# A three-part kernel on one core: loads put in order of need, routing counts as 128x128 products, and row products beside the last logits

## Chip, cores and metric

The kernel runs on one core of one Trainium2 chip. The metric is the device time of one execution in microseconds. Engines are called TensorE (PE, with its weight loads PEld), VectorE (DVE), ScalarE (ACT), GpSimd (POOL) and SyncE (SP). An engine that issues DMAs has a queue of its own (SPq, ACTq, POOLq in the rows).

## What is computed

```
# 1. gated linear attention, q k v f: [4, 8, 768, 48]
f = 1 / (1 + exp(-f_logit))
for t in range(S):
    state = f[:, :, t, :, None] * state + einsum('bhd,bhe->bhde', k[:, :, t], v[:, :, t])
    y[:, :, t] = einsum('bhd,bhde->bhe', q[:, :, t], state)
# 2. dense layer on x = y as [3072, 384]; w_in [384, 2048], w_out [2048, 384]
h = x @ w_in;  g = maximum(h, 0) + log1p(exp(-abs(h)));  x = g @ w_out
# 3. eight experts, capacity 3072 / 8 = 384 tokens each, w1 [8, 384, 1024], w2 [8, 1024, 384]
logits = x @ w_gate                     # [3072, 8]
# all (token, expert) pairs in falling order of their logit: a token takes an
# expert if it has none yet and the expert has room
out[mask_e] = maximum(x[mask_e] @ w1[e], 0) @ w2[e]
```

## The kernel before

Everything is written engine by engine: each engine runs one list of instructions in order, and semaphores tie the lists together. Work on attention is cut into 8 steps (half a sequence of one batch, 384 tokens) of 4 units (a pair of heads). Unit `u` has pieces: the clamp and logarithms of the forget gate (`lim`, `log`), running sums and their differences (on TensorE `Da`, `Db`, `Dc` for units 0 to 3; for later units VectorE's scan and differences, `R1` to `R4`, called 15, 25, 35 for unit 5), exponentials on ScalarE (`Xa`, `Xb`, `Xc`; `X2`, `X3`, `X4`), products with k and q (`Wa`, `Wb`, `Wc` on VectorE for units 0 to 3, on GpSimd for the later ones), turned keys `T`, chunk states `KV`, scores `S`, outputs `Y`.

**First stage.** Units 0 to 3 run alone, in three lists written out by hand: `TENSOR_EARLY`, `SCALAR_EARLY` and `VECTOR_EARLY`. The preparation of units 4 and 5 is woven into them. All loads and the stores of finished features (`store_features`, into the transposed tile `xT`) are issued by SP in program order; each may wait, and then all behind it wait. Only the second half of unit 3's store is issued by ScalarE. The weights `wi` and `wo` come in halves of 1.5 MB, `woT` is 3 MB and serves only the product of the gate matrix with `w_out` (`gate_product`), so that logits come out of the dense layer as eight more columns. `stage`, the tile that holds a unit's output until it is stored, has two slots, so ScalarE's eviction of unit `u` waits for the store of `u - 2` (L855).

**Dense layer.** Slots `n` from 0 to 129. Slot `n` computes hidden tile `n` of 128 features for 384 tokens (`hidden`, L1402: three matmuls, each two passes of 128x384), ScalarE and VectorE turn it into `g`, and two slots later `project` (L1417) adds it to three banks of rows. Pieces of the next step's units lie between them. In the last step (slots 112 on) `project` is put off: `last_logits` alone gives the logits, so that routing can begin, and the 48 row products (`last_rows`, L1449) are done beside the first routing.

**Routing and experts.** The greedy assignment is done expert by expert, in eight calls of `route`. VectorE computes each token's best free expert (L1107 to L1113) and compares its value with 63 thresholds (`above`, L1128). TensorE counts per expert: 24 matmuls with 8 columns of `best` as weights (L1501, result in 8 partitions), VectorE sets `flag` in 8 partitions (L1132), TensorE spreads it (L1504, 8 rows deep), and VectorE narrows the thresholds. Five such rounds, then `sums` (L1506, 8 wide, and L1507), ties (L1510, L1511) and the list of tokens (`onelow`, L1201; 24 matmuls, L1517; read by ScalarE, L899). These are 14 points `point(kn, j)`, and between them TensorE does a fixed number of products of the expert before: `BESIDE` gives the numbers, `UP_DOWN` their order: nine transposes of the gathered rows (`T`, L1528, into the banks that hold the result of the expert before until L920 has read it), evicted in three copies (L904), then up products (L1538, 24) and down products (L1547, 24). Of the first routing the products beside are `last_rows`, by `ROWS_FIRST` and `ROWS_BESIDE`. GpSimd gathers rows from `x2_dram` (L764) and weights (L773), and scatters results (L783). The first gather waits for the last rows' store (L546).

The lines in the rows: L457 loads f, L468 k and q, L434 stores features, L985 reads scores, L1329 computes them, L1349 and L1366 outputs, L1432 last logits, L1441 their sum, L813 takes the absolute value of a hidden tile.

## Time and profile before

| | |
|---|---|
| median of three runs | 1062.89 us (1062.75 to 1063.04) |
| the profiled execution, its own time | 1059.64 us |
| its span | 1057.5 us |
| TensorE busy | 999.0 us (94%), 9422 matmul records |
| VectorE, ScalarE, GpSimd busy | 539.7, 458.1, 287.5 us |
| moved by DMA | 74.46 MB, 70 GB/s in the mean |
| first `hidden` starts | 64.65 us |
| first count of the first routing | 676.33 us |
| an expert with the next routing beside it | 41.8 us |

The span is cut into 40 slices on the page, 26.4 us each; TensorE's digits are 6, 5, 7 in the first three, then 9 until slice 27 (about 710 us), where a 7 and an 8 stand. DMA is at 5, 9 and 3 tenths in the first three. A busy share is a mean over a stretch: a stage with a chain that passes from engine to engine shows as several engines half busy.

### The profile page before, as it was taken

What the parts mean: (1) busy time and instruction counts of PE and PEld (TensorE: products, weight loads), DVE (VectorE), ACT (ScalarE), POOL (GpSimd) and SP (SyncE); (2) the same over time, 40 slices, a digit from 0 to 9 for tenths busy, and PEclk for the clock granted to TensorE, in tenths of its full rate; (3) what the DMA queues carried; (4) which work ended last, traced back from release to release, by engine and by line L of the source; (5) the groups of instructions that cost most, each with busy time, mean ns of one, the idle gap of its engine ahead of it and who ended that gap; (6) DMA issues with size and microseconds to landing.
All of it is one profiled execution on the core that took longest, in us unless ns stands there. A gap on an engine that the chain in (4) does not pass through costs nothing.

```text
span 1057.5 us, 23141 instructions
## 1 busy us (share of the span) xinstructions
PE 999.0 (94%) x9422; PEld 598.6 (57%) x9422; DVE 539.7 (51%) x1283; ACT 458.1 (43%) x1078; POOL 287.5 (27%) x279
## 2 busy tenths in 40 slices
PE   6579999999999999999999999878999999999996
PEld 5546655655656655655655654445555555555553
DVE  7465454544544554554554322474665665756600
ACT  6266466566666666656656546101111111111120
POOL 1065233433533433523433200010302112113021
PEclk9689999999999999999999999997999999999999
DMA  5931211111111111111111000022413304314220
GB/s 156 334 91 31 57 35 52 52 35 48 56 35 48 56 33 48 59 30 48 60 30 35 12 30 0 8 77 81 152 64 114 142 23 165 128 38 164 90 75 23
DMA packets 51306, 74.46 MB, mean 70 GB/s; under 512 B 27009, under 2 KB 45569, under 8 KB 48769
## 3 DMA queue, kind: packets, MB, share of 16 engines
q1 hardware_dynamic: 45344, 38.27, 12.4%
q0 software_dynamic: 5376, 34.61, 8.9%
q8 instruction: 75, 1.23, 0.5%
q14 instruction: 31, 0.25, 0.1%
q10 hardware_dynamic: 480, 0.11, 0.1%
HBM read 58.80 MB, written 9.44 MB: 65 GB/s over the span
## 4 chain that ended last, share of the span: by engine, by line
PE 90%; ACT 3%; DVE 2%; DMA 2%; issue 1%; SPq 1%; POOL 0%; ACTq 0%; POOLq 0%; DVEq 0%
PE banks L1402 24%; PE banks L1417 22%; PE banks L1538 13%; PE banks L1547 11%; PE banks L1449 3%; PE banks L1329 3%; PE banks L1501 3%; PE banks L1349 2%; PE banks L1324 2%; PE banks L1366 1%; PE banks L1559 1%; PE banks L1307 1%; DMA xT<-work 1%; ACT work L904 1%; PE banks L1294 1%
## 5 line engine op out<-in xcount | busy, mean ns | idle before, releaser
L1402 PE MATMUL banks<-xT,wi 128*128 128x384 f32 x768 | 274.1, 495 | 2.4 <-DVE g L1003 1.2
L1417 PE MATMUL banks<-wo,g 128*128 128x392 f32 x672 | 245.4, 501 | 0.0
L704 POOL TENSOR_TENSOR work<-work 128x384 f32<-128x384 f32 x112 | 131.4, 1193 | 250.1 <-ACT work L620 239.2
L1402 PEld LDWEIGHTS banks<-xT,wi 128*128 128x128 f32 x768 | 140.3, 190 | 96.2 <-DVE work L1003 5.9
L1417 PEld LDWEIGHTS banks<-wo,g 128*128 128x128 f32 x672 | 121.2, 190 | 74.0
L1538 PE MATMUL banks<-work 128*128 128x384 f32 x384 | 148.3, 513 | 5.4 <-ACT work L904 5.4
L813 ACT ACTIVATE sp<-banks 128x384 f32<-128x384 f32 x128 | 62.8, 491 | 201.5 <-PE banks L1402 201.5
L1003 DVE SCALAR_TENSOR_TENSOR g<-banks,sp 128x384 f32<-128x384 f32 x112 | 62.1, 554 | 145.0 <-ACT sp L817 145.0
L1547 PE MATMUL banks<-work 128*128 128x384 f32 x336 | 119.8, 492 | 0.0
L909 ACT ACTIVATE work<-banks 128x384 f32<-128x384 f32 x64 | 31.4, 491 | 201.9 <-PE banks L1538 201.9
L710 POOL TENSOR_TENSOR work<-work 128x384 f32<-128x384 f32 x84 | 84.7, 1022 | 125.7 <-ACT work L627 125.7
L1538 PEld LDWEIGHTS banks<-work 128*128 128x128 f32 x384 | 68.4, 193 | 43.3 <-ACT work L904 7.5
L569 DVE TENSOR_TENSOR work<-work 128x384 f32<-128x384 f32 x140 | 86.2, 647 | 3.5 <-ACT work L620 3.5
L1547 PEld LDWEIGHTS banks<-work 128*128 128x128 f32 x336 | 62.2, 190 | 39.4
L817 ACT ACTIVATE sp<-sp 128x384 f32<-128x384 f32 x128 | 66.9, 523 | 4.1
L815 ACT ACTIVATE sp<-sp 128x384 f32<-128x384 f32 x128 | 66.9, 523 | 4.0
L773 POOL DMA_INDIRECT work<-in_w,widx x16 | 15.8, 988 | 187.9 <-DVE widx L1159 185.5
L591 DVE TENSOR_TENSOR_SCAN work<-chunkstart,work 128x384 f32<-128x384 f32 x28 | 28.4, 1014 | 61.4 <-ACT work L678 61.4
L968 DVE TENSOR_TENSOR_SCAN work<-work 112x336 f32<-112x336 f32 x32 | 40.7, 1272 | 34.6 <-ACT work L846 34.6
L1128 DVE TENSOR_TENSOR work<-weff,cand 128x1512 bf16<-128x1512 f32 x32 | 55.1, 1723 | 0.0
L994 DVE COPY_PREDICATED work<-levmask,banks 128x96 f32<-128x96 uint32 x192 | 50.5, 263 | 6.6
L620 ACT ACTIVATE work<-work 128x384 f32<-128x384 f32 x112 | 51.7, 509 | 4.3 <-DVE work L569 4.3
(164 smaller groups left out, 1023.6 us busy)
## 6 DMA issues: line engine op xcount, KB each, us to landing
work<-in_f SPq DMA_DIRECT2D x64, 72.0 KB, 2.1
work<-in_k SPq DMA_DIRECT2D x64, 72.0 KB, 2.0
work<-in_q SPq DMA_DIRECT2D x64, 72.0 KB, 2.0
work<-in_v SPq DMA_DIRECT2D x32, 144.0 KB, 2.1
x_rows<-x2s SPq DMA_DIRECT2D x7, 576.0 KB, 3.3
xT<-work SPq DMA_DIRECT2D x94, 36.0 KB, 1.9
wi<-in_w_in SPq DMA_DIRECT2D x2, 1536.0 KB, 10.7
work<-in_w_outT SPq DMA_DIRECT2D x1, 3072.0 KB, 16.3
```

The costliest lines, as they stand in the source:

```text
L569: nc.vector.tensor_tensor(by_group(diff[:, m % 3, :], n), view, view[:, :, ref:ref + 1].broadcast_to([P, TOK // n, n]), ALU.subtract).then ...
L704: ops.tensor_tensor(dst[rows, z, :], src[rows, s, :], expo[rows, (7 * u + e) % EXPO, :], ALU.mult).then_inc(done, 1)
L710: ops.tensor_tensor(lev[rows, z, j, :].rearrange(halves, h=2, n=n), halves_of(s, n)[rows], expo[rows, (7 * u + j + 3) % EXPO, :].rearrange ...
L813: nc.scalar.activation(sp[:, m, :], h_ps[:, m, 0:TOK], ACT.Abs).then_inc(s_abs, 1)
L815: nc.scalar.activation(sp[:, m, :], sp[:, m, :], ACT.Exp, scale=-1.0).then_inc(s_ex, 1)
L817: nc.scalar.activation(sp[:, m, :], sp[:, m, :], ACT.Ln, bias=1.0).then_inc(s_ln, 1)
L1003: nc.vector.scalar_tensor_tensor(out=g_last[:, ft, :] if late else g[:, n % 4, :], in0=h_ps[:, n % 2, 0:TOK], scalar=0.0, in1=sp[:, n % 2, :],
L1128: ready(V.tensor_tensor(above, weff[:, :].rearrange("p (c o) -> p c o", o=1).broadcast_to([P, NC, TMAX]), tried.rearrange("p (o t) -> p o ...
L1402: last = nc.tensor.matmul(h_ps[:, n % 2, 0:TOK], wi[:, kk, ft * P:(ft + 1) * P], xT[:, t % 2, kk, :], start=(kk == 0), stop=(kk == KT - 1))
L1417: last = nc.tensor.matmul(x2_ps[:, m, 0:OW], g[:, n % 4, m * P:(m + 1) * P], wo[:, ft, :], start=(ft == 0), stop=(ft == FT - 1))
L1538: last = nc.tensor.matmul(h_ps[:, a % 2, 0:CAP], w1_sb[:, par, n, a * P:(a + 1) * P], xgT[:, n, :], start=(n == 0), stop=(n == KT - 1))
L1547: last = nc.tensor.matmul(x2_ps[:, n, 0:DM], hid[:, a, n * P:(n + 1) * P], w2_sb[:, par, a, :], start=(a == 0), stop=(a == FT2 - 1))
```

## The change

1. **Loads.** `wi` half 0, `woT` and `wo` half 0 are issued by ScalarE at three places of its list; SP issues the loads of units 3 to 7 and the stores of units 0 to 3 in a new order, and the second halves of `wi` and `wo` and the routing constants behind them.
2. **Order of the first stage.** `T3` stands ahead of `KV2`; `KV3 S3` ahead of `Y2 Y3`; preparation of units 4 and 5 stands behind unit 3's scores.
3. **Full form.** `best`, `flag` and `sums` get tiles of 128 columns or zeroed rows, so that the counts, the flag's product and the first of the sums' two products are 128x128. Rows of the result beyond 8 aren't used.
4. **Rows beside logits.** 3 row products go ahead of the last logits, 2 ahead of the sum of quarters, 7 ahead of the first count (before: 12 there).
5. **First routing.** Maxima, first choices and magnitude of the 21 earlier token tiles, and the routing constants, are computed beside the last hidden tiles; the first routing works with unscaled logits and scales only the maxima.
6. **List.** `onelow` is written in two halves; for expert 0 the list's matmuls start behind the first.
7. **Products.** Up products wait for their own copy of the turned rows, not for all three. Expert 0's transposes go tile by tile as each gather lands; for the later experts three of nine transposes stand ahead of the flag's product.

```diff
-BESIDE = [0, KT * ST + 2] + [1, 4] * (ROUNDS - 2) + [1, 5] + [3, 3, 8]
+BESIDE = [ST, KT * ST - ST + 2] + [1, 4] * (ROUNDS - 2) + [1, 5] + [3, 3, 8]
-ROWS_FIRST = 12
+ROWS_FIRST = (3, 2, 7)
 TENSOR_EARLY = order("""
-    ... Dc2 S1 Da3 Y1 Db3 KV2 Dc3 S2 Y2 T3 S3 KV3 Y3 gate0""")
+    ... Dc2 S1 Da3 Y1 Db3 T3 KV2 Dc3 S2 KV3 S3 Y2 Y3 gate0""")
 SCALAR_EARLY = order("""
-    log0 Xa0 Xb0 T0 log1 Xc0 Xa1 KV0 Xb1 log2 Xc1 Xa2 Y0 T1 KV1 Xb2 log3 Xc2 log4 T2 Xa3 Y1 KV2 Xb3 Xc3
-    Y2 X24 log5 T3 X34 KV3 X44 Y3 X25 X35""")
+    log0 wi0 Xa0 Xb0 T0 log1 Xc0 Xa1 KV0 Xb1 log2 Xc1 woT0 Xa2 Y0 T1 KV1 Xb2 log3 Xc2 wo0 T2 Xa3 Y1 T3 KV2 Xb3
+    Xc3 KV3 log4 Y2 Y3 X24 X34 X44 log5 X25 X35""")
 VECTOR_EARLY = order("""
-    ... lim4 Wa2 KV1 Wb2 S1 R14 Wc2 Wa3 R24 KV2 S2 Wb3 Wc3 lim5 R34 S3 R44 KV3 R15 gate0 R25 R35""")
+    ... lim4 Wa2 KV1 Wb2 S1 Wc2 Wa3 KV2 Wb3 S2 Wc3 KV3 S3 R14 R24 R34 R44 lim5 R15 gate0 R25 R35""")
-        best = sb("best", [P, NC, E], BF16)
+        best_wide = sb("best_wide", [P, (NC - 1) * E + P], BF16)
+        best = best_wide[:, 0:NC * E].rearrange("p (c e) -> p c e", e=E)
-        sums = sb("sums", [P, 2 * E], BF16)
+        sums = sb("sums", [P, P], BF16)
 # SP's queue
-            load_wi(0)
             ... wg
-            ... woT
+            load_v(3)
             load_kq(4)
-            load_v(3)
+            store_features(0)
             load_f(5)
-            load_wo(0)
-            load_v(4)
-            load_wi(1)
             load_kq(5)
-            for u in range(UNITS):
-                store_features(u)
-                if u == 1:
-                    load_v(5)
-                    load_wo(1)
-                    ... con
-                if 6 <= u + 4 < UNITS:
+            store_features(1)
+            load_v(4)
+            store_features(2)
+            load_v(5)
+            load_f(6)
+            load_kq(6)
+            store_features(3)
+            load_v(6)
+            load_f(7)
+            load_wi(nc.sync, 1)
+            load_wo(nc.sync, 1)
+            ... con
+            load_kq(7)
+            load_v(7)
+            for u in range(PAIRS, UNITS):
+                store_features(u)
+                if u + 4 < UNITS:
                     ... load_f, load_kq, load_v of u + 4
 # VectorE, last hidden tiles
+                if n == LAST - 11:
+                    routing_constants()
+                elif n == LAST - 9:
+                    dve.wait_ge(s_x2ev, STEPS - 1)
+                    link(magnitude(earlier, big[:, 1:2]))
+                elif n == LAST - 7:
+                    best_of(earlier)
+                elif n == LAST - 5:
+                    first_of(earlier)
 # TensorE
-    last = nc.tensor.matmul(ring[0:E, 0, 0:TMAX], best[:, c, :], above[:, c, 0:TMAX],
+    last = nc.tensor.matmul(ring[:, 0, 0:TMAX], best_wide[:, c * E:c * E + P], above[:, c, 0:TMAX],
-    last = nc.tensor.matmul(ring[:, 1, 0:TMAX], ones_b[0:E, :], flag[0:E, 0:TMAX], start=True, stop=True)
+    last = nc.tensor.matmul(ring[:, 1, 0:TMAX], ones_b[:, :], flag[:, 0:TMAX], start=True, stop=True)
-    nc.tensor.matmul(ring[0:E, 2, 2 * E:2 * E + 1], sums[:, 0:E], ones_b[:, 0:1], start=True, stop=True)
+    nc.tensor.matmul(ring[:, 2, 2 * E:2 * E + 1], sums[:, :], ones_b[:, 0:1], start=True, stop=True)
-                            pe.wait_ge(s_xgT, (kn + 1) * KT)
+                    if a == 0:
+                        pe.wait_ge(s_xgT, kn * KT + n + 1)
+                beside_ = BESIDE if kn else [0, BESIDE[0] + BESIDE[1]] + BESIDE[2:]
```

## Rows read from the trace of the kernel before

**Rows 1.** Busy time by stretch: length, engines (busy, instructions), clock, DMA share, GB/s.
```profile
30.00:40.00 10.00, 7.64 (x170) 6.52 (x162) 7.02 (x17) 4.42 (x13) 0.00 (x0) 0.56 1.04 339
40.00:50.00 10.00, 4.34 (x115) 3.53 (x115) 4.79 (x14) 0.00 (x0) 0.00 (x0) 0.61 1.11 320
```

**Rows 2.** Instructions by time, first stage: start, length, engine, line, operation [idle before].
```profile
29.63 0.36 DVE L985 TENSOR_TENSOR work<-banks,leafmask 128x192 f32<-128x192 f32 x1 [3.15 <-PE banks L1329]
...
39.11 7.81 SPq L434 DMA_DIRECT2D xT<-work  x10
...
41.79 1.82 PE L1329 MATMUL banks<-work 48*64 48x32 f32 x68 [2.41 <-issue]
...
51.20 0.55 ACT L855 ACTIVATE work<-banks 112x192 f32<-112x192 f32 x2 [11.25 <-DMA xT<-work]
51.56 3.82 SPq L434 DMA_DIRECT2D xT<-work  x6
...
57.20 0.89 SPq L468 DMA_DIRECT2D work<-in_k  x2
...
61.26 1.91 SPq L434 DMA_DIRECT2D xT<-work  x2
...
64.65 2.17 PE L1402 MATMUL banks<-xT,wi 128*128 128x384 f32 x6 [0.21 <-DMA xT<-work]
```

**Rows 3.** Instructions by time, from the last logits to expert 0's first up product.
```profile
664.08 0.83 PE L1432 MATMUL banks<-work,wo 128*8 128x384 f32 x8 [2.28 <-DVE work L1003]
...
666.70 9.70 PE L1449 MATMUL banks<-wo,work 128*128 128x384 f32 x24 [0.28 <-ACT logits L887]
...
672.15 1.73 DVE L1128 TENSOR_TENSOR work<-weff,con 128x1512 bf16<-128x1512 f32 x1
...
676.33 0.92 PE L1501 MATMUL banks<-work,best 128*8 128x63 bf16 x24
...
711.76 0.95 POOL L764 DMA_INDIRECT work<-x_rows,idx  x1 [7.58 <-DMA x_rows<-x2s]
...
717.83 2.18 PE L1528 MATMUL banks<-ident,work 128*128 128x128 f32 x9 [2.03 <-DMA work<-x_rows,idx]
...
720.59 2.92 PE L1538 MATMUL banks<-work 128*128 128x384 f32 x4 [0.58 <-ACT work L904]
```

**Rows 4.** Instructions by time, one expert with the next routing beside it.
```profile
844.59 0.92 PE L1501 MATMUL banks<-work,best 128*8 128x63 bf16 x24
844.70 1.13 ACT L920 ACTIVATE work<-banks 128x1152 f32<-128x1152 f32 x1 [5.31 <-PE banks L1547]
...
845.88 0.20 PE L1504 MATMUL banks<-flag,ones_b 8*128 8x63 bf16 x1 [0.37 <-ACT work L920]
...
847.89 1.56 PE L1538 MATMUL banks<-work 128*128 128x384 f32 x4 [0.69 <-ACT work L904]
...
849.38 0.92 PE L1501 MATMUL banks<-work,best 128*8 128x63 bf16 x24
...
850.23 0.91 PE L1538 MATMUL banks<-work 128*128 128x384 f32 x2
...
851.07 0.20 PE L1504 MATMUL banks<-flag,ones_b 8*128 8x63 bf16 x1
...
854.14 0.92 PE L1501 MATMUL banks<-work,best 128*8 128x63 bf16 x24
...
869.85 1.45 PE L1538 MATMUL banks<-work 128*128 128x384 f32 x4
...
871.14 0.18 PE L1510 MATMUL banks<-tie,upto_b 128*128 128x24 bf16 x1
...
878.51 0.75 PE L1517 MATMUL banks<-where,work 128*128 128x3 f16 x24
...
879.12 1.54 PE L1538 MATMUL banks<-work 128*128 128x384 f32 x4
```

**Rows 5.** Groups by line and form, 760 to 1010 us: count, busy us, mean ns, idle.
```profile
L1517 PEld LDWEIGHTS banks<-where,work 128*128 128x128 f16 x144 | 4.5, 96 | 2.1 <-issue 1.3
```

More of the change, by code:

```diff
@@ L409, in build @@
         s_xg = [sem(f"s_xg{i}") for i in range(2)]
+        s_xg_first = [sem(f"s_xg_first{m}") for m in range(ST)]
         s_w1 = [sem(f"s_w1{i}") for i in range(2)]
@@ L748, in _ @@
             nc.gpsimd.memset(run[:, :], 0.0).then_inc(s_set, 1)
+            nc.gpsimd.memset(best_wide[:, NC * E:], 0.0).then_inc(s_set, 1)
+            nc.gpsimd.memset(flag[:, :], 0.0).then_inc(s_set, 1)
+            nc.gpsimd.memset(sums[:, :], 0.0).then_inc(s_set, 1)
             pool.sem_inc(s_stored, 1)
@@ L869, in _ @@
                         features_out(act, u, 1)
+                elif name == "wi":
+                    load_wi(nc.scalar, 0)
+                elif name == "woT":
+                    act.dma_start(woT, w_outT.rearrange("(k p) f -> p k f", p=P)).then_inc(s_woT, 16)
+                elif name == "wo":
+                    load_wo(nc.scalar, 0)
                 elif name == "log":
@@ L1021, in gate_columns, with note, link, of_token @@
                 ).then_inc(s_gatec, 1)
+            steps_done = [0]
+            def note(ins):
+                ins.then_inc(s_chain, 1)
+                steps_done[0] += 1
+            def link(ins):
+                note(ins)
+                dve.wait_ge(s_chain, steps_done[0])
+            def of_token(ap, cs):
+                return ap[:, cs].rearrange("p (c o) -> p c o", o=1).broadcast_to([P, cs.stop - cs.start, E])
+            def of_expert(ap, cs):
+                return ap.rearrange("p (o e) -> p o e", o=1).broadcast_to([P, cs.stop - cs.start, E])
+            def best_of(cs):
+                V = nc.vector
+                link(V.tensor_reduce(top[:, cs], logits[:, cs, :], AX.X, ALU.max))
+                link(V.tensor_tensor(t3b[:, cs, :], logits[:, cs, :], of_token(top, cs), ALU.is_ge))
+                link(V.tensor_tensor(t3[:, cs, :], t3b[:, cs, :], of_expert(rev, cs), ALU.mult))
+            def first_of(cs):
+                V = nc.vector
+                link(V.tensor_reduce(bstar[:, cs], t3[:, cs, :], AX.X, ALU.max))
+                note(V.tensor_tensor(best[:, cs, :], of_expert(rev, cs), of_token(bstar, cs), ALU.is_equal))
+            def magnitude(cs, out):
+                link(nc.vector.scalar_tensor_tensor(out=t3[:, cs, :], in0=logits[:, cs, :], scalar=-1.0,
+                                                    in1=logits[:, cs, :], op0=ALU.mult, op1=ALU.max))
+                return nc.vector.tensor_reduce(out, t3[:, cs, :], AX.XY, ALU.max)
+            earlier, later = slice(0, NC - TT), slice(NC - TT, NC)
+            def routing_constants():
+                dve.wait_ge(s_set, 8)
+                dve.wait_ge(s_con, 16)
+                note(nc.vector.tensor_copy(ones_b[:, :], ones))
+                note(nc.vector.tensor_scalar(tokno[:, :], colno, part, -float(N // 2), ALU.add, ALU.add))
+                note(nc.vector.tensor_scalar(nremT[:, 0:1], part[0:E, :], -1.0, float(E), ALU.mult, ALU.add))
+                note(nc.vector.tensor_copy(nremT[:, 1:2], nrem[0:E, 0:1]))
+                note(nc.vector.tensor_copy(upto_b[:, :], upto))
             for name, u in VECTOR_EARLY:
@@ L1085, in _ @@
[L1085 to L1092 removed]
+            link(nc.vector.tensor_scalar(weff[:, :], top[:, :], big_all[:, 2:3], None, ALU.mult))
             def route(kn, slot):
                 def chain(ins):
[L1099 removed]
+                    link(ins)
@@ L1516, in point @@
                     for c in range(NC):
+                        if kn == 0 and c == 0:
+                            pe.wait_ge(s_half, 1)
+                        elif kn == 0 and c == NC // 2:
+                            pe.wait_ge(s_rd, LIST + 1)
                         last = nc.tensor.matmul(ring[:, 2, 288:288 + ST], onelow[:, c, :], where[:, c, :],
@@ L1523, in product @@
                 kind, a, n = UP_DOWN[m]
+                if kind == "T" and kn == 0:
+                    a, n = n, a
                 if kind == "T":
+                    if kn == 0:
+                        if a == 0:
+                            pe.wait_ge(s_xg_first[n], 16)
+                    elif (a, n) == (0, 0):
+                        pe.wait_ge(s_xg[par], (half + par) * 48)
                     if (a, n) == (0, 0):
-                        pe.wait_ge(s_xg[par], (half + 1) * 48)
                         pe.wait_ge(s_y, kn + 1)
```

117 lines of the change are left out of this document (53 added, 64 removed).

## The prediction

> **What bounds the kernel now.** I read the busy shares of short stretches first, then the time-ordered view of the stretches in which TensorE is not full, the chain that ended last there, and the groups of instructions for the price of one weight load. TensorE is busy in all of the time from 84 us to 610 us, and the change touches nothing there, so what is won ahead of that stretch moves it forward as it is. Three places are left.
>
> (1) The first 65 us. From 30 to 50 us the DMA engines are full (share over 1.0) and TensorE is busy for 7.6 and 4.3 of 10 us, at 0.56 and 0.61 of its clock [rows 1]; the page's DMA line has the same from 26 to 53 us. All weights (9.4 MB) and all inputs go through SP's one queue in program order. ScalarE's eviction of unit 2 waited 11.25 us for the store of unit 0's features: SP issued that store at 39.11 only, behind the loads of unit 5, and it landed behind the weights. The first `hidden` starts at 64.65, 3.4 us after SP began the last store at 61.26 [rows 2]. (2) From the last logits to expert 0's products, 664 to 724 us. The first count starts at 676.33, because 12 row products (24 passes) stand ahead of it and run 9.70 us, part of it after idle time of 2.28 us; VectorE had its comparison ready at 672.15 + 1.73 = 673.88. The gathers start at 711.76, 7.58 us waited for the last store of rows; expert 0's first up product starts at 720.59, 2.76 us after its first transpose [rows 3]. (3) Seven rounds of routing beside an expert, 41.8 us each. Within a round VectorE's chain and TensorE's pieces alternate [rows 4].
>
> **Counts in full form.** A pass of 128x384 takes 0.323 us in a row of them: four from 869.85 end at 871.14 = 1.29, and the count there, all 128x128, starts at once. Two from 850.23 end at 850.88, but the 8-row product starts at 851.07: 0.19 us lost where the form changes. The same happens ahead of each 8-wide count, and about 0.1 behind it [rows 4]. 24 counts take 0.85 us with that exit, some 31 ns each. In full form I take 24 x 31 = 0.75 us, no exit and no entry. The bounds of one matmul of 128x128 with 63 columns: 25 ns from the list product (24 from 878.51 to 879.12, 128x128 with 3 columns) and 96 ns if each load (mean 96 ns) stood by itself [rows 4, 5]. I take the lower end because the f16 load is of the same size and is covered there, so it should be beside 63 columns too.
>
> What of it reaches the end: from one count group to the next it is 854.14 - 849.38 = 4.76 us. That is 0.85 + 0.84 to the flag's product at 851.07, and 3.07 until VectorE's comparison is back. The 3.07 stays (VectorE's chain; TensorE has 8 passes = 2.58 us in it). The first part becomes 0.75 + 0.65 + 0.02 = 1.42 for 1.69: 0.27 won; the flag is ready 1.29 after the group's start, so it does not cut in. Four such pieces a routing are 1.1 us, and the sums' product (also 8 wide) 0.05.
>
> **Three transposes ahead of the flag's product.** They wait for `ysb` of the expert before. Today the eviction starts at 844.70, takes 1.13, and the flag's product starts at 845.88, 1.49 us after the last down pass ended (the entry of 0.2 is in it). After: 1.49 + 3 x 0.125 + 0.02 = 1.88, so VectorE gets its answer 0.39 later; from there 2.94 us to the next count instead of 3.50, since the up product no longer waits for all three copies (0.69 idle at 847.89 now falls away, VectorE is late next). 4.82 against 4.99 us: 0.17 won [rows 4]. Sum of a routing beside an expert: 1.1 + 0.05 + 0.17 = 1.35; six of them 8.1, and 1.2 for the one beside expert 0: **9.3 us**. The rest of such a turn (list product to next count, 22 passes) is TensorE's own and stays; the list in two halves adds one short VectorE instruction with 0.5 us of slack. The last expert's up products start after the first copy, not the third: **0.7 us**.
>
> **From the logits to expert 0.** Three row products (1.94 us) go into the 2.28 us idle ahead of 664.08: cover enough. Two more (1.3 us) stand ahead of the sum of quarters, which started 0.8 us after the last logits' pass: the logits come 0.5 us later. Seven are left ahead of the count: 14 x 0.323 = 4.52. VectorE's chain is shorter than that: the earlier 21 tiles' magnitude, maxima and first choices now stand beside the last hidden tiles, where VectorE idles 1.4 to 2.3 us between its instructions of 0.56 us and each added piece is 0.7 to 1.2 us (cost 0; at most 0.3 if one piece is late). First count at 667.25 + 4.5 = 671.8 for 676.33: 4.5 won if the clock stays full, 2.8 if it falls as now. I take 4.5, because the idle time ahead of it is filled. The full form gives another 1.5 in this routing. So last store and list come 6.0 earlier; both are needed for the gathers, and today they end within 0.4 us of each other, so neither half alone pays. The two halves of the last list product only save 0.3 on the list's side, and the store then is last. The transposes per gathered tile and the up product per copy turn 2.76 us into about 0.95: 1.8 more. The issues of the three gathers stay [rows 3]. Sum **7.8 us**; bounds 5.5 and 9.5.
>
> **The first stage.** Moved DMAs: `wi` half 0, `woT` and `wo` half 0 to ScalarE's queue, behind `log0`, `Xc1` and `Xc2`; three issues at SP's 0.45 to 0.95 us apiece [rows 2], so at most 3 us on ScalarE, which is no longer last in this stretch once its 11.25 us wait is gone. No row shows weights on that queue. Bound below: small loads land in the 2 us of the last store's (3.4 less its issue of 1.4). Bound above: they wait as the 9.6 us store did. I take 3 to 4 us, since they no longer stand behind 1.5 MB in one ring, and they are asked for one unit ahead. Store 0 now goes out after `kq4` (about 24 us), so ScalarE's 11.25 us goes. What is late next is TensorE's order itself. VectorE takes unit 1's scores at 29.63, behind a TensorE stall of 2 us for which the trace names no releaser, with the DMA full; `woT` will still be in flight then. I take 28.8 (27.6 to 29.6). Today unit 2's scores are on TensorE at 41.79 + 1.82, 14 us later, with stalls of 1.4 (at 32.5) and 2.4 us (at 39.4) in between. Without them it is 10.2; between 8.4 at full clock and 10.8 at half I take 9.8, so t = 38.6. Unit 3's scores now follow at t + 4.3 and both evictions at t + 7.9 and t + 10.1. SP's queue is the new wait: store 2 (six issues, 3.8 us), then `v5`, `f6` and `kq6` (seven issues of 0.45, 3.2 us) stand ahead of store 3, which so starts at t + 14.9 (7.9 + 3.8 + 3.2) although its data is there at t + 10.1; 3.4 more to the first hidden: t + 18.3 = 56.9 for 64.65 [rows 2]. 7.75 won. Preparation of units 4 and 5, moved behind, runs on ScalarE and GpSimd in just that wait (4.6 + 3.9 us on ScalarE), so ScalarE reaches the first hidden tile about 2.6 us after it starts, not 3.8: 1.2 more. Sum **9 us**; bounds 5 and 12.5. If SP did not wait, the moved preparation would come out from under its cover and cost some 2.6 us, and the first stage would still gain 12.
>
> **Sum.** 9 + 7.8 + 9.3 + 0.7 = 26.8 us. The profiled execution took 1059.64 us (span 1057.5, 2.14 around it), so 1032.8; the median of the runs is 1062.89, 3.25 above it, and with the same offset the forecast is **1036 us**.
>
> **Rivals.** A: the first stage keeps its stalls. With `woT` and `wo` now on a ring beside SP's, the small loads and TensorE's own stalls stay as they are, and only the 11.25 us wait moves to SP's queue. For it: the same bytes, the DMA full at 20 to 34 us all the same. Against: 4.6 MB of the second halves leave that stretch. Gain 2 in place of 9: 1043.
>
> B, **slower than before**: the full-form weight load is not covered. Each count's matmul then takes the 96 ns of its load instead of 31; 24 x 5 x 8 = 960 matmuls x 65 ns = 62 us: 1098. It decides from 28 ns added to each matmul (26.8 us / 960). Against it stands the list product at 25 ns apiece with the same load [rows 4, 5]. In between, load and columns one behind the other (25 + 26 = 51 ns): 20 ns x 960 = 19 us, 1055.
> The Trainium skill, page "TensorE: Matmul & The Clock Gate", section "LDWEIGHTS (loading the stationary operand)", lets a load take columns / 1.2 ns, 107 ns for 128 columns and 7 for 8; an estimate by that figure is 76 ns x 960 = 73 us more, 1109 us. The trace disagrees for 16-bit loads, at 25 ns a pair.
>
> C: the first stage runs at full clock and SP's queue is no wait, because unit 2's features are stored well before unit 3's: first hidden at 52, gain 14: 1031.
>
> **How the numbers follow.** Forecast 0.63, A 0.14, B 0.03 at the full price and 0.07 at 51 ns, C 0.10, other delays 0.03. The range 1025 to 1048 holds the forecast with its bounds (9.3 may be 6 to 11.5), A and C. About 0.2% (2 us) is what a measurement of this kernel can tell from no change. Faster by more: 0.94 (all but B's full price and a stall that eats everything); within: 0.02; slower: 0.04.
>
> **What would show it.** In the profile after: the count's group of 24 in 0.75 us and the passes before it ending without 0.2 us; period of two experts' first counts 40.4 for 41.8; flag's product 1.9 us after the last down pass; first count of the first routing near 671.8 - 9 = 663; gathers 15 us earlier than 711.76 (9 + 6.0); first `hidden` near 57, with SP's last store of the first stage starting late behind `kq6`. Wrong if the counts' matmuls start over 35 ns apart, if the first hidden is over 60 us or under 53, or if TensorE waits for VectorE in the last hidden tiles.

## The result and the profile after

| | before | after |
|---|---|---|
| median | 1062.82 us (1062.22 to 1063.04) | 1049.66 us (1047.98 to 1051.47) |
| the profiled execution, its own time | 1059.64 us | 1049.29 us |
| its span | 1057.5 us | 1047.5 us |
| first `hidden` | 64.65 us | 67.95 us |
| first `project` | 74.94 us | 80.67 us |
| last logits' pass | 664.08 us | 669.88 us |
| an expert with the next routing beside it | 41.80 us | 40.77 us |

The ratio is 0.9877, with a 95% interval from 0.986 to 0.9895. So 13.2 us are won and not 26.8, and 1049.7 lies just outside the range of 1025 to 1048. The profiled execution of before was a quick one of its kernel: between the two spans there are 10.0 us.

The first stage ends 5.7 us later than before where 9 us were to be won; all 5.7 are there already at the first `project`, and the last logits have the same distance (5.8). Behind them 15.8 us come back, where 17.8 were forecast. These two sums give the span's 10.0.

The stretches of the first stage, after (length, TensorE's products, its loads, VectorE, ScalarE, GpSimd with counts, granted clock, DMA share, GB/s). The third and fourth stand against [rows 1]:

```profile
10.00:20.00 10.00, 3.91 (x97) 3.12 (x97) 4.49 (x10) 4.90 (x14) 0.00 (x0) 0.84 0.96 258
20.00:30.00 10.00, 9.56 (x274) 8.38 (x274) 7.00 (x21) 5.34 (x14) 0.00 (x0) 0.82 0.44 142
30.00:40.00 10.00, 5.36 (x189) 4.31 (x181) 7.67 (x20) 4.97 (x14) 0.00 (x0) 1.00 1.05 352
40.00:50.00 10.00, 7.06 (x221) 6.02 (x221) 4.01 (x12) 3.72 (x12) 0.00 (x0) 0.83 0.54 137
...
60.00:70.00 10.00, 4.98 (x27) 1.79 (x20) 5.62 (x7) 5.28 (x15) 7.75 (x7) 0.84 0.50 124
```

There are two new holes: TensorE is busy for 3.91 us between 10 and 20 us, where the DMA engines are now nearly full, and for 4.98 us from 60 to 70. By time, as in [rows 2]:

```profile
6.29 0.41 ACTq L447 DMA_DIRECT2D wi<-in_w_in  x1
...
19.17 0.82 PE L1301 MATMUL banks<-ident,work 112*128 112x112 f32 x3 [6.01 <-DMA work<-in_f]
...
40.93 0.76 PE L1427 MATMUL banks<-work 64*48 64x64 f32 x17 [2.95 <-issue]
...
57.29 4.39 SPq L442 DMA_DIRECT2D xT<-work  x6
...
59.45 0.55 ACT L870 ACTIVATE work<-banks 112x192 f32<-112x192 f32 x2 [1.97 <-PE banks L1427]
...
62.25 3.61 POOL L715 TENSOR_TENSOR work<-work 128x384 f32<-128x384 f32 x3 [57.41 <-ACT work L631]
...
64.27 0.89 SPq L484 DMA_DIRECT2D work<-in_q  x2
65.21 1.27 SPq L442 DMA_DIRECT2D xT<-work  x2
...
67.95 3.85 PE L1463 MATMUL banks<-xT,wi 128*128 128x384 f32 x6 [5.02 <-DMA xT<-work]
...
72.07 2.10 PE L1463 MATMUL banks<-xT,wi 128*128 128x384 f32 x6
...
76.40 2.20 PE L1463 MATMUL banks<-xT,wi 128*128 128x384 f32 x6 [1.94 <-DVE g L1024]
...
80.67 1.58 PE L1478 MATMUL banks<-wo,g 128*128 128x392 f32 x4
```

The half of `wi` (1.5 MB) on ScalarE's queue at 6.29 makes TensorE wait 6.01 us for unit 2's forget-gate load, two transfers of 72 KB. Unit 3 is evicted at 60.0, but SP issues its store at 65.21, behind `kq6`. Then the first tile runs at half clock (3.85 us for six passes that take 2.10 next; 0.52 granted from 68 to 71.5 us), GpSimd begins the preparation at 62.25, and `project` follows the first `hidden` by 12.7 us, where it was 10.3.

The first routing and its gathers, against [rows 3]:

```profile
673.05 4.78 PE L1510 MATMUL banks<-wo,work 128*128 128x384 f32 x14 [0.28 <-ACT logits L908]
677.67 0.92 PE L1565 MATMUL banks<-work,best_wide 128*128 128x63 bf16 x24
...
712.10 0.95 POOL L778 DMA_INDIRECT work<-x_rows,idx  x1 [7.72 <-DMA x_rows<-x2s]
...
719.83 0.90 PE L1602 MATMUL banks<-ident,work 128*128 128x128 f32 x3 [2.15 <-DMA work<-x_rows,idx]
720.98 2.66 PE L1613 MATMUL banks<-work 128*128 128x384 f32 x4 [0.24 <-ACT work L925]
```

Measured from the last logits, the count comes 4.5 us earlier, the gathers 5.5 and the first up product 5.4: what is won at the gathers stays, and nothing is added behind them in this execution, because the third gathered tile, issued at 715.00, only lands at 719.8, 4.8 us later, where it was 3.1 before (714.73 and 717.83).

One expert with the routing beside it, against [rows 4]:

```profile
841.01 0.92 PE L1565 MATMUL banks<-work,best_wide 128*128 128x63 bf16 x24
841.21 1.13 ACT L941 ACTIVATE work<-banks 128x1152 f32<-128x1152 f32 x1 [5.31 <-PE banks L1622]
841.97 0.27 DVE L1195 TENSOR_SCALAR flag<-banks,nremT 8x63 bf16<-8x63 f32 x1 [5.15 <-PE banks L1565]
842.49 0.52 PE L1602 MATMUL banks<-ident,work 128*128 128x128 f32 x3 [0.56 <-ACT work L941]
842.84 0.19 PE L1568 MATMUL banks<-flag,ones_b 128*128 128x63 bf16 x1
...
845.78 0.92 PE L1565 MATMUL banks<-work,best_wide 128*128 128x63 bf16 x24 [0.58 <-DVE work L1191]
...
850.33 0.92 PE L1565 MATMUL banks<-work,best_wide 128*128 128x63 bf16 x24 [0.21 <-DVE work L1191]
```

Group to group is 4.55 us for 4.76. But the first group to the second is 4.77, as before (4.79), and flag's product starts 1.83 us behind its group though the flag is ready at 842.24. The loads of the counts, by form, from 760 to 1010 us:

```profile
L1565 PEld LDWEIGHTS banks<-work,best_wide 128*128 128x128 bf16 x705 | 24.6, 98 | 23.1 <-issue 22.4
```

### The profile page after: what moved, and what is told of

It is laid out like the page before. It is cut to its first block, busy times and chain, and to the rows that moved or that the text cites. A ratio compares the mean times of both kernels' runs of the same rounds, so it can differ in the third digit from the quotient of the medians.

```text
span 1047.5 us, 23160 instructions
## 1 busy us (share of the span) xinstructions
PE 982.1 (94%) x9422; PEld 594.4 (57%) x9422; DVE 541.8 (52%) x1297; ACT 458.1 (44%) x1078; POOL 292.1 (28%) x282
## 4 chain that ended last, share of the span: by engine, by line
PE 80%; DVE 12%; ACT 2%; issue 2%; DMA 1%; SPq 1%; POOL 1%; ACTq 0%; POOLq 0%; DVEq 0%
PE banks L1463 24%; PE banks L1478 22%; PE banks L1622 8%; PE banks L1613 7%; DVE work L1191 5%; PE banks L1390 3%; PE banks L1565 3%; PE banks L1410 2%; PE banks L1510 2%; PE banks L1385 2%; PE banks L1427 2%; PE banks L1634 1%; PE banks L1368 1%; PE banks L1355 1%; DVE junk L1196 1%
## 5 line engine op out<-in xcount | busy, mean ns | idle before, releaser
L828 ACT ACTIVATE sp<-banks 128x384 f32<-128x384 f32 x128 | 62.8, 491 | 201.9 <-PE banks L1463 201.9
L1613 PE MATMUL banks<-work 128*128 128x384 f32 x384 | 142.2, 504 | 0.3 <-ACT work L925 0.2
L1622 PE MATMUL banks<-work 128*128 128x384 f32 x336 | 119.6, 491 | 0.0
L930 ACT ACTIVATE work<-banks 128x384 f32<-128x384 f32 x64 | 31.4, 491 | 191.2 <-PE banks L1613 191.2
L788 POOL DMA_INDIRECT work<-in_w,widx x16 | 15.8, 989 | 171.7 <-DVE widx L1222 169.2
L602 DVE TENSOR_TENSOR_SCAN work<-chunkstart,work 128x384 f32<-128x384 f32 x28 | 28.2, 1008 | 63.4 <-ACT work L689 63.4
```

The source lines that it names most:

```text
L828: nc.scalar.activation(sp[:, m, :], h_ps[:, m, 0:TOK], ACT.Abs).then_inc(s_abs, 1)
L1613: last = nc.tensor.matmul(h_ps[:, a % 2, 0:CAP], w1_sb[:, par, n, a * P:(a + 1) * P], xgT[:, n, :], start=(n == 0), stop=(n == KT - 1))
L1622: last = nc.tensor.matmul(x2_ps[:, n, 0:DM], hid[:, a, n * P:(n + 1) * P], w2_sb[:, par, a, :], start=(a == 0), stop=(a == FT2 - 1))
```

## The experiments

Each time is a median of four; all stand against runs of the kernel before on the same chip (medians 1060.8 to 1062.4). S0 to S3 are the times at which VectorE takes the scores of units 0 to 3: before 17.5, 29.6, 43.7, 54.8; after 24.2, 35.2, 47.8, 53.5.

**1. Which part brings what.** `late_parts_only` has the loads and the three lists of before and all the rest of the change. `full_form_only` is the kernel before with the wide `best`, `flag` and `sums` alone.

```diff
# late_parts_only, on the changed kernel
-    ... T3 KV2 Dc3 S2 KV3 S3 Y2 Y3 gate0        (and the other two lists, SP's loads)
+    ... KV2 Dc3 S2 Y2 T3 S3 KV3 Y3 gate0        (as before)
# full_form_only, on the kernel before
-    matmul(ring[0:E, 0, 0:TMAX], best[:, c, :], ...)
+    matmul(ring[:, 0, 0:TMAX], best_wide[:, c * E:c * E + P], ...)
```

> The kernel before with everything of the change except the first stage: loads and the three hand-written lists are as before, all routing, row product and transpose edits are in. Theory (late parts gain 15.8 us, the first stage lost 5.7): 1062.9 - 15.8 = 1047 us, faster than the changed kernel by 2 to 3 us or more (its median lost some 13 in all), first hidden at 64.65. Rival (the first stage's edits are neutral, and the later stretch differs for another reason): 1050 us or more.

> The kernel before with one edit: counts, flag's product and sums' product as 128x128. Theory (no loss where the form changes): round 4.54 for 4.76 us, an expert's turn shorter by 1.4 us (4 times 0.22, 0.2 at either end of the first count, 0.1 at the sums), eight routings: 10 to 11 us, 1052 us. Rival (weight loads of 128 columns uncovered): over 1062 us.

`late_parts_only` took 1043.71 us (0.983, 0.9809 to 0.9851) and `full_form_only` 1051.02 (0.9898, 0.9872 to 0.9924). So the later parts win 18.5 us, 11.4 of them by the form of the operands alone, and the two edits of the first stage together cost 5 to 6 (6.0 by the medians, 5.2 at the first `project`, 80.67 against 75.49). In `full_form_only` a turn takes 40.72 us, no longer than after the whole change (40.77): the pieces of a turn that are not the form bring nothing together.

**2. Loads against order.** `loads_only_early` keeps the three lists of before, with the words for the weights in them; `order_only_early` has the new lists and SP's loads of before.

```diff
# loads_only_early: lists of before with wi0 behind log0, woT0 behind Xc1, wo0 behind Xc2
# order_only_early: new lists without these words
-    load_f(4); wg; load_v(3); load_kq(4); store_features(0); ...
+    load_f(4); load_wi(0); wg; woT; load_kq(4); load_v(3); load_f(5); load_wo(0); load_v(4); load_wi(1); ...
```

> The changed kernel with the three hand-written lists of before (the three load words of ScalarE kept at their places): new load order, preparation of units 4 and 5 woven in as before. Theory (the moved preparation lost its cover; both kernels with an earlier store had the first hidden at 61 to 62 but the first project at 78 to 79 against 74.9 before): first project follows the first hidden by 10.3 us, as before, instead of 12.7 to 16.9: 1042 to 1046 us. Rival (only the wi transfer and SP's order cost, the moved preparation is free): same as the changed kernel, 1049 us or more.

> The changed kernel with the loads of before (all on SP in the old order), and only the three lists in the new order. Theory (the 11 us wait of ScalarE for unit 0's store stays, and the preparation is exposed on top): first hidden 62 to 65, first project 3 to 5 us later than before's 74.9: 1046 to 1050 us. Rival (the new order alone brings the units' scores together and is the gain of this stage): under 1043.7 us, the time with neither edit.

1041.82 us (0.981, 0.9779 to 0.9841) and 1048.22 (0.9869, 0.9849 to 0.989). Against the 1043.7 with neither, the loads win about 2 us, less than the 5.6 us over which the four runs of `loads_only_early` scatter, and the order costs 4.5. Added up that is 2.6 and not 6: each edit makes the other dearer. Nor do all of the 4.5 us belong to the first stage. In the traces `order_only_early` is 2.5 us behind at the first `project` (78.02 for 75.49), and it loses 1.8 more from the first gather to expert 0's first up product (8.97 us for 7.20), where the two kernels are the same. Its `project` follows the first `hidden` by 10.7 us, so under the old loads the order shows in a later first `hidden` (67.29 for 65.20).

**3. The two waits seen in the trace.** `wi_later` moves half 0 of `wi` from behind `log0` to beside `woT0`; `store3_first` lets SP store unit 3 right behind unit 2; `both_loads` does both.

```diff
-    log0 wi0 Xa0 ... Xc1 woT0 ...
+    log0 Xa0 ... Xc1 wi0 woT0 ...
# store3_first
             store_features(2)
+            store_features(3)
             load_v(5); load_f(6); load_kq(6)
-            store_features(3)
```

> The changed kernel with one edit: ScalarE issues wi half 0 next to woT (behind Xc1), not behind log0. Theory (the wi transfer on ScalarE's ring holds up SP's small loads; TensorE waited 6.0 us at 13 to 19 us for unit 2's f): that wait goes, unit 0's scores are read near 17.5 instead of 24.2 us. Then 4.5 MB meet unit 3's and 4's small loads at 20 to 32 us, so 2 to 4 of the 6 us come back as waits there: 1044 to 1048 us. Rival (SP's late last store and the moved preparation set the first hidden tile whatever happens before): first hidden stays within 1 us of 68, 1049 to 1050 us.

> The changed kernel with one edit: SP stores unit 3's features directly behind unit 2's, ahead of the loads v5, f6, kq6. Theory (SP's order is what the first hidden tile waits for: unit 3's output was evicted at 60.0 us, SP's store of it went out at 65.2, first hidden 67.95): store at 61.7, first hidden near 64.5, 1046 to 1047 us. Rival (preparation of units 4 and 5 on ScalarE, GpSimd and VectorE is what stands between, slot 0 to 2 then wait for it): first hidden 3.4 us earlier but steady state within 1 us of now, 1049 us.

> Both edits together. Theory (two waits in a row, independent): the gains add, 1041 to 1045 us, first hidden near 60. Rival (DMA bandwidth itself bounds the stage: 13 MB at 350 to 400 GB/s is 35 us, any order only moves the wait): within 1.5 us of the better of the two alone.

`wi_later` took 1045.29 us (0.9839, 0.9816 to 0.9863), `store3_first` 1046.67 (0.9868, 0.9822 to 0.9915), `both_loads` 1047.19 (0.9868, 0.9836 to 0.99). `wi_later` takes the 6.01 us wait away (S0 17.98 for 24.20) and wins 4 us. Both edits together win no more than one (the three intervals overlap), with a first `hidden` at 61.11 and `project` at 77.97. With `store3_first` the first `hidden` starts at 61.98, 6 us earlier, yet `project` only at 78.63, 16.7 us behind it. The forecast had such a case: if SP does not wait, the preparation comes out from under its cover. From the traces its price is 6.4 us (16.7 for 10.3), not 2.6.

**4. Is the distance between two units TensorE's own?** `weights_last` (new lists) and `last_old` (lists of before) issue `wi0 woT0 wo0` only behind ScalarE's last piece ahead of unit 3's outputs or scores (`KV3`, at 38.6 us, and `Xc3`, at 32.8 us).

```diff
# weights_last
-    log0 wi0 ... Xc1 woT0 ... Xc2 wo0 ... Xc3 KV3 log4 Y2 Y3 ...
+    log0 ... Xc1 ... Xc2 ... Xc3 KV3 wi0 woT0 wo0 log4 Y2 Y3 ...
# last_old, on loads_only_early
+    ... KV2 Xb3 Xc3 wi0 woT0 wo0 Y2 ...
```

> The changed kernel with one edit: ScalarE issues wi half 0, woT and wo half 0 together behind unit 3's chunk states, no bulk load before. Theory (bulk loads in flight slow small loads and leave TensorE without instructions): no stall over 0.6 us without a releaser between unit 1's and unit 3's scores; unit 2's scores are read 9 to 10.5 us after unit 1's, as the prediction had it, not 12.6 to 14.5; unit 3's near 43. The first hidden then waits for SP's store or for woT (6 MB, 16 us from about 40): 57 to 60, 1040 to 1044 us. Rival (the stall is in the order of the pieces itself, whatever the DMA does): unit 2's scores again 12.5 us or more behind unit 1's.

> The new loads under the lists of before, with all three large weights issued behind Xc3 on ScalarE (about 36 to 40 us). Theory A (TensorE's score phases stall while the DMA engines are full): units 0 to 2 are scored 8 to 10 us apart, as with the weights last under the changed order (9.5 and 8.1), not 11.2 and 13.0 as in the same kernel with early weights; the weights then come late, and TensorE waits for them ahead of gate0 or of the first hidden product, so the whole is 1038 to 1043 us. Theory B (the distance is TensorE's own work): 11 to 13 us apart here too.

1042.75 us (0.9811, 0.979 to 0.9832) and 1039.79 (0.9786, 0.977 to 0.9803). S0 to S3 are 18.7, 28.2, 36.3, 42.1 and 17.9, 27.3, 34.8, 43.2: 9.4 us and 7.4 to 8.1 us apart, against 11.2 and 13.0 in `loads_only_early`. The stretches of `weights_last`:

```profile
20.00:30.00 10.00, 8.63 (x295) 7.26 (x295) 9.16 (x26) 8.08 (x23) 0.00 (x0) 1.00 0.27 66
30.00:40.00 10.00, 7.13 (x270) 6.16 (x265) 8.37 (x22) 4.29 (x14) 0.00 (x0) 0.86 0.33 76
40.00:50.00 10.00, 5.54 (x166) 4.66 (x159) 5.12 (x14) 2.15 (x6) 0.00 (x0) 0.50 0.98 369
50.00:60.00 10.00, 4.22 (x20) 0.99 (x24) 4.21 (x4) 5.11 (x13) 7.18 (x7) 0.50 1.06 337
```

With the DMA engines at 0.27 and 0.33 TensorE keeps full pace in the second unit. The bill comes 20 us later: the transfers then fill 40 to 70 us, and `gate0` waits 7.8 us for `woT`. In `last_old` the first `hidden` waits:

```profile
PEld banks L1462 <- issue: 8.5, 6, 7.0
...
PE banks L1462 <- DMA xT<-work: 6.2, 1, 6.2
```

These are its waits from 50 to 66 us (total, times, longest), and both are one wait, for the last store of features: it was issued at 51.03, and TensorE went on at 60.20. So what the full DMA engines delay moves to wherever the weights are put. It is of two kinds, a transfer that TensorE waits for, as here, and the stalls named "issue", of which `weights_last` has none over 0.6 us; the account of the prediction below comes back to them.

**5. Spreading the weights.** `wi` half 0 behind `Y0`, `woT` ahead of `Y1`, `wo` half 0 last, `wi`'s second half ahead of SP's store 2; under the new lists, with unit 3 stored behind unit 2 (`spread_new`), and under those of before (`spread_old`).

```diff
-    log0 wi0 ... Xc1 woT0 Xa2 Y0 T1 ... Xc2 wo0 T2 Xa3 Y1 T3 KV2 Xb3 Xc3 KV3 ...
+    log0 ... Xc1 Xa2 Y0 wi0 T1 ... Xc2 T2 Xa3 woT0 Y1 T3 KV2 Xb3 Xc3 KV3 wo0 ...
             load_v(4)
+            load_wi(nc.sync, 1)
             store_features(2)
```

> The changed kernel with the weights' loads spread out: the first half of the up weights is issued by ScalarE behind unit 0's Y (about 24 us) instead of behind log0, the transposed down weights ahead of unit 1's Y (about 34 us), the down weights' first half behind KV3; SP issues the up weights' second half ahead of unit 2's store and stores unit 3 right behind unit 2. Theory A (full DMA engines stall TensorE's instruction stream, and the order as such is sound): unit 1's to unit 2's scores 8 to 10 us apart as in the run with all weights behind KV3 (8.1), no wait of over 2 us put down to issue, the first hidden product at 56 to 60, the first project at 70 to 73, so 1037 to 1040 us. Theory B (the order itself costs what the comparison of order alone with the late parts alone gave, 4.5 us, through preparation that lost its cover): scores close up, but the project still comes 13 or more behind the first hidden product and the time is 1042 to 1046 us.

> The new loads under the three lists of before, with the same spreading: up weights' first half behind unit 0's Y, transposed down weights ahead of unit 1's Y, down weights' first half behind Xc3, SP's second half of the up weights ahead of unit 2's store. Theory A (full DMA engines stall the score phases): S1 to S2 falls from 13.0 us to 9 to 11, first hidden product below 60, project below 71, so 1038 to 1041 us against 1041.8 without the spreading. Theory B (the placing of the large loads no longer matters once q, k and v come ahead of them): 1041 to 1043 us.

1044.77 us (0.9846, 0.9829 to 0.9862) and 1038.88 (0.9795, 0.9775 to 0.9815). S1 to S2 did not close up in either (14.6 and 14.0 us; the DMA share is 1.02 to 1.05 from 30 to 50 us), so the first theory's hope for it was wrong. But the pair shows what the order costs (with unit 3's earlier store as a second difference): the first `hidden` starts at the same time in both (59.75 and 59.36), `project` at 75.82 and 69.94. That is 16.1 us behind it and 10.6.

**6. Scores side by side, or preparation behind?** `new_prep` is `spread_new` with the preparation of units 4 and 5 alone back in its early places.

```diff
 VECTOR_EARLY
-    ... S1 Wc2 Wa3 KV2 Wb3 S2 Wc3 KV3 S3 R14 R24 R34 R44 lim5 ...
+    ... S1 R14 Wc2 Wa3 R24 KV2 Wb3 S2 Wc3 KV3 R34 S3 R44 lim5 ...
 SCALAR_EARLY
-    ... Xc2 T2 ... KV3 wo0 log4 Y2 Y3 X24 X34 X44 log5 ...
+    ... Xc2 log4 T2 ... KV3 wo0 X24 Y2 X34 Y3 X44 log5 ...
```

> The kernel with spread loads and the changed order, where only the preparation of units 4 and 5 goes back to its early places: VectorE's first two pieces behind unit 1's scores, the third ahead of unit 3's, ScalarE's behind KV3 and between the two evictions. Units 2 and 3 are still scored one behind the other and unit 3 is stored right behind unit 2. Theory A (the lost cover of the preparation is the cost): the first project product follows the first hidden by 10 to 12 us and not by 16.1, and the whole takes 1039 to 1041 us against 1044.8. Theory B (the two units' scores side by side are the cost): the distance stays at 14 or more, 1043 us or over. Theory C (the preparation now delays the evictions): the first hidden comes 2 to 4 us later, about 1042 us.

1040.63 us (0.98, 0.9781 to 0.9819): 4.1 us less than `spread_new`. The first `hidden` is at 60.16 and `project` at 70.87, 10.7 us behind. What the new order costs is the preparation that lost its cover. The two units' scores side by side cost at most 1 to 2 us: against `spread_old`, `new_prep` is 1.8 us slower with overlapping intervals, and its `project` comes 0.9 later. `spread_new` first, then `new_prep`:

```profile
57.17 3.61 POOL L715 TENSOR_TENSOR work<-work 128x384 f32<-128x384 f32 x3 [52.34 <-ACT work L631]
...
64.02 4.52 DVE L580 TENSOR_TENSOR work<-work 128x384 f32<-128x384 f32 x4
64.25 5.13 POOL L715 TENSOR_TENSOR work<-work 128x384 f32<-128x384 f32 x4
...
69.09 0.47 ACT L828 ACTIVATE sp<-banks 128x384 f32<-128x384 f32 x1
...
71.32 3.34 PE L1463 MATMUL banks<-xT,wi 128*128 128x384 f32 x6 [2.82 <-DVE g L1024]
```

```profile
61.05 2.76 DVE L580 TENSOR_TENSOR work<-work 128x384 f32<-128x384 f32 x4
62.32 3.42 POOL L715 TENSOR_TENSOR work<-work 128x384 f32<-128x384 f32 x3 [2.80 <-ACT work L631]
...
64.37 0.47 ACT L828 ACTIVATE sp<-banks 128x384 f32<-128x384 f32 x1
...
66.59 2.20 PE L1463 MATMUL banks<-xT,wi 128*128 128x384 f32 x6 [1.60 <-DVE g L1024]
```

In the first, GpSimd had done none of this work before 57.17; in the second it had begun by then (its idle time ahead of 62.32 is 2.80 us). But GpSimd's own work is only 2.5 us of the chain that holds the third hidden tile back until 71.32 (from 57.2 to 59.7). Behind it the chain runs over ScalarE and VectorE. VectorE's preparation product of 128x384 takes 0.55 us while GpSimd is idle (all 93 such cases in the kernel before: 0.53 to 0.55) and up to 1.36 beside it, so the four in a row take 4.52 us in place of 2.76, and the scan ahead of them 1.58 in place of 0.96. ScalarE's list has the pieces that follow them ahead of the first hidden tile's absolute value (L828), which so starts at 69.09 and not at 64.37, and the third hidden tile waits for what comes of it (66.59 in the second).

**7. Transposes behind flag's product again.** `T_behind_flag` is the changed kernel with `BESIDE` as before; `best` is `spread_old` with the same line.

```diff
-BESIDE = [ST, KT * ST - ST + 2] + [1, 4] * (ROUNDS - 2) + [1, 5] + [3, 3, 8]
+BESIDE = [0, KT * ST + 2] + [1, 4] * (ROUNDS - 2) + [1, 5] + [3, 3, 8]
```

> The changed kernel with the three transposes of a turn again behind flag's product instead of ahead of it (the list of groups beside the sums back to 0 and KT*ST+2). By the prediction, the step won 0.17 us in each of seven turns on the waiting chain: 1.2 us slower than the changed kernel, 1050.9 us, with flag's product 0.2 earlier behind the last group and the next count 0.2 later. The rival (the form change between the transposes costs what their place wins, as the turn measured 40.76 us for seven instead of 40.4) has no difference: 1049 to 1050 us.

> The spread loads under the three lists of before (1038.9 us, the fastest so far), and besides the three transposes of a turn again behind flag's product. Theory A (the step was a loss: in the traces the period of two experts' first counts is 40.77 us with the transposes ahead and 40.24 with them behind): six turns of 0.53, so 3.2 us less, 1035.7 us (1034.5 to 1037). Theory B (the 0.53 is a matter of that one kernel's timing): no difference, 1038 to 1040 us.

`T_behind_flag` took 1046.31 us (0.9847, 0.9812 to 0.9882), 3.3 us less than the changed kernel though with overlapping intervals, and `best` 1035.12 (0.9753, 0.9735 to 0.9771), 3.8 less than `spread_old`. The traces say it more sharply: a turn takes 40.23 to 40.24 us in both and 40.77 with the transposes ahead, and six turns of 0.53 are 3.2. The same rows as above, in `T_behind_flag`:

```profile
840.76 0.92 PE L1565 MATMUL banks<-work,best_wide 128*128 128x63 bf16 x24
840.96 1.13 ACT L941 ACTIVATE work<-banks 128x1152 f32<-128x1152 f32 x1 [5.31 <-PE banks L1622]
841.71 0.27 DVE L1195 TENSOR_SCALAR flag<-banks,nremT 8x63 bf16<-8x63 f32 x1 [5.14 <-PE banks L1565]
842.04 0.20 PE L1568 MATMUL banks<-flag,ones_b 128*128 128x63 bf16 x1 [0.37 <-DVE flag L1195]
842.23 1.17 PE L1602 MATMUL banks<-ident,work 128*128 128x128 f32 x9
...
843.42 1.53 PE L1613 MATMUL banks<-work 128*128 128x384 f32 x4
...
845.00 0.92 PE L1565 MATMUL banks<-work,best_wide 128*128 128x63 bf16 x24
```

Flag's product starts 1.28 us behind the group for 1.83, the second group 4.24 for 4.77, and the up product has the same place, 2.66 and 2.67 us behind the group's start. `best` beats both kernels: 26.2 us less than the one before, 14.5 less than the change as it was made.

## Why the prediction was wrong, step by step

**The full form: right.** Forecast 0.27 a round and 1.15 a turn; measured 0.21 (4.76 to 4.55) and 1.08 in `full_form_only`. A load takes 98 ns as against 87 ns for 8 columns (96 in [rows 5]), and 24 counts still take the same 0.92 us, so it is covered and rival B falls at both prices. One sign missed by its wording only: the group was to take 0.75 us, which is the distance of 24 starts (31.4 ns each before, 31.5 after), and a row of the timeline adds the length of the last. The Trainium skill lets a load take its columns / 1.2 ns (page "TensorE: Matmul & The Clock Gate", section "LDWEIGHTS (loading the stationary operand)"), and an estimate from that figure, 107 ns in place of the 31 that a count takes, is 73 us more for the kernel. The trace does not agree for these 16-bit loads: the counts stay 31.5 ns apart, and the kernel with this edit alone is 11.4 us faster.

**Transposes ahead of flag's product: wrong in sign.** I set "2.94 us to the next count instead of 3.50" against 0.39 of delay and took 0.17 won. Both terms were measured: 2.94, and a delay of 0.55. But in `T_behind_flag` it is 2.96 us from flag's product to the next count too. The shorter way comes from the up product that waits for its own copy, not from the move. I had priced two edits as one, and the gain of the one paid for the other. By itself the copy-wise wait wins 0.5 us a turn (4.24 for 4.73 in `full_form_only`) and the move costs 0.53. The transposes wait on TensorE for ScalarE's copy, which ends at 842.34, and the flag's product, ready at 842.24, is queued behind them.

**From the logits to expert 0: 5.4 us of 7.8 in this execution, 7.2 in another.** The count (4.5 of 4.5) and the gathers (5.5 of 6.0) came as forecast. The 1.8 us behind them did not: the transposes per tile and the up product per copy save 1.6 us behind the third tile (2.76 to 1.15), but that tile landed 1.7 us later behind its issue. That is no price of the change: of the 14 profiles with this code eight have 7.2 to 7.7 us from the first gather to the first up product and six, this one among them, 8.1 to 9.4, each with a gather that took 4.6 to 5.5 us to land. In `late_parts_only` it is 7.20, for 8.84 in the kernel before, and the whole step wins 7.2 us there. What makes a gather late no run shows.

**The expert's turns and the last one.** From expert 0's first up product to the count beside expert 1 1.9 us were won (forecast 1.2), over the six turns from there 6.1 (8.1): the transposes' move took what is missing. At the last expert's up product it was 0.7, as forecast. Another 1.7 us were in no step: the last expert's 48 up passes take 15.72 us and not 17.41. The granted clock is 0.79 from 1012 to 1020 us in the kernel before and 1.00 in the same place after. The shorter wait is not the cause, since `full_form_only` has the wait of before (1.31 and 0.69 us) and 15.75 us for the passes, and the other profiles all have 15.72: the kernel before is alone with its 17.41 among 16. Without these 1.7 us, which may be chance of one profiled execution, the late parts have won 14.1 us in the trace. `late_parts_only` gives 18.5 in the medians, but 15.9 between the spans, since the profiled execution of before lies 3.2 us under its kernel's median.

**The first stage: 5.7 us lost in place of 9 won. This is the step that failed**, in three of its terms: the landing time of small loads, TensorE's distance between two units, and the cover of the moved preparation. The first `hidden` is 11.0 us late against the forecast (67.95 for 56.9): 6.4 of them stand at unit 1's scores (35.21 for 28.8), 2.8 between those and unit 2's, and 1.9 behind these (20.2 for 18.3). The first `project` adds 3.6 (12.7 us behind the first `hidden`, where 10.3 less 1.2 was forecast).

- "I take 3 to 4 us, since they no longer stand behind 1.5 MB in one ring": unit 2's two forget-gate loads, issued from 10.80 on, took 5.9 and 7.7 us to land (2.4 and 2.1 before) and held TensorE until 19.17 (before: issued from 10.44 on, used at 13.68). In the three other kernels with `wi0` behind `log0` the wait was 2.6, 2.8 and 3.8 us. Another queue did not take the 1.5 MB out of their way: the DMA share is 0.96 from 10 to 20 us. The Trainium skill says of the DMA engines (page "DMA: Bandwidth & Descriptors", section "Queues, rings and completion order") that each goes round the rings that hold work, a packet at a time. The trace agrees in so far as the small loads landed at 16.7 and 19.1 us, with the bulk in flight from 6.3 to 16.8, but late. I had called this rival A and held it for less likely.
- Unit 2's scores at unit 1's plus 9.8 us: it took 12.6. TensorE's stalls named "issue" stayed. Experiment 4 shows that they belong to full DMA engines, not to the order of the pieces, and the packets' times below show what they wait for.
- SP's order as the new wait: right. Store 3 came 5.2 us after the eviction ended, and the first `hidden` started 2.7 behind it (3.4 forecast).
- Preparation "runs on ScalarE and GpSimd in just that wait", with 1.2 more won: wrong. The first `project`, not the first `hidden`, closes the stage. GpSimd's pieces ahead of it take 14.4 us (3.61 + 3.55 + 5.14 + 2.07) and started at 62.25, 5.7 us ahead of the first `hidden`. Before, the first of them ran from 52.35 us on. I had priced ScalarE's part and followed neither GpSimd's nor VectorE's, whose pieces take up to 2.5 times as long beside GpSimd (experiment 6): the four ahead of the first hidden tile's activation took 4.52 us, where they were 2.76 before.

**Rival A** was the nearest by its mechanism, but it has no place for the lost cover and the transposes, so its time (1043) is 7 us short; 1055, the middle case of B, lies nearer to 1049.7 by chance, as none of its loads went uncovered. A's counter-argument had a wrong size too: the second halves of `wi` and `wo` are 3.1 MB, not 4.6. C did not come.

**The stalls named "issue", and what stays open.** They are TensorE's instructions coming over the same DMA engines. The profile has a queue of kind instruction, with 75 packets of 16 KB in the whole span for 9422 products and as many loads: one for every 126 products. Over all 16 profiles TensorE stalled for more than 0.6 us with no releaser 34 times, by 0.8 to 3.3 us, and always at the same products of its stream: the 470th, the 596th, the 721st or 722nd, and the 847th or 848th. Each time a packet of that queue had ended 1.2 to 1.6 us before TensorE went on. In the kernel before, for one, packets end at 26.25, 32.57 and 40.48 us, and TensorE goes on at 27.83, 33.92 and 41.79. Where the DMA share was under 0.55, the next packet began 0.3 to 2.0 us behind such a product (15 cases, with the 344th product, 126 ahead of the 470th, taken in); in the kernel before, with shares of 0.90 to 1.06, it began 3.7 to 5.5 us behind. So behind the first 4 of the 72 score products the stall is 2.41 us in [rows 2] and 2.22 in `spread_old`, with a DMA share about 1.0, and 0.21 in `last_old` with a share of 0.30. Open is what makes some gathers take 4.6 us and more to land, and why only one profile in 16 has the lower clock in the last expert. No run changed the number of instructions in the first stage, so what a shorter stream would win there is not shown.

## What to carry to other kernels

Price each edit of a bundle alone: a wait that is loosened and a piece that is moved ahead can show their sum as zero while one wins 3 us and the other loses it, and a piece that itself waits for another engine must not be placed ahead of one that is ready. While the DMA engines are full, moving bulk to another queue did not help the small loads; bulk has to be placed in time, after what is needed first and before the next stage needs it, and each such place must be paid somewhere. A stage ends with the last chain it feeds, so work that is moved out of a slack region must be followed through every engine that shares in it (here GpSimd, VectorE, which slows down beside it, and ScalarE's list), not only to the product that starts the next stage. And bulk in flight delays more than data: this kernel's straight stream of instructions came over the same engines.

## What was not expected of the hardware

- TensorE stalled 0.8 to 3.3 us at places 126 products apart in its stream when the DMA share was about 1, each time until 1.2 to 1.6 us after a packet of 16 KB of its instructions had ended, and 0 to 0.3 us at the same places when the share was near 0.3.
- VectorE's product of 128x384 in f32 took 0.55 us alone and up to 1.36 us while GpSimd was at work.
- With a transfer of 1.5 MB on one engine's queue, loads of 72 KB on another's took 5.9 and 7.7 us to land, and 2.4 and 2.1 us without it.
- The same passes of the last expert took 17.41 us in one profile and 15.72 to 15.75 in the 15 others, by the granted clock alone (down to 0.5, the lower level of 1.2 GHz, from 1016 to 1018 us), and two kernels with the same waits ahead of them fell on either side.
